# Attention core and gated convolution: x turned a pair later from two buffers, bulk loads held back, three convolution blocks on VectorE

**Profiler page.** One profiled execution on the slowest core, in us unless ns is written; L12 is line 12 of the kernel. 1 busy time (PEld: TensorE's weight loads), 2 busy tenths in 40 slices (PEclk: granted clock), 3 DMA queues, 4 the chain that ended last, 5 costly groups with the idle time before them and its releaser, 6 DMA issues.

```text
span 519.6 us, 13578 instructions
## 1 busy us (share of the span) xinstructions
PE 497.4 (96%) x5610; PEld 425.2 (82%) x5610; DVE 304.3 (59%) x492; ACT 261.9 (50%) x450; POOL 222.2 (43%) x224
## 2 busy tenths in 40 slices
PE   6999999999979999999999999999999999999993
PEld 6889898989879997678888788888887777888872
DVE  4788888899866664386506568222465669322231
ACT  2666666767676313554626575222545758322320
POOL 3079999999999980437620001100010002100001
PEclk9999999999999999999999999999999999999998
DMA  8242544242994000007569499111471886111101
GB/s 280 79 146 75 161 139 145 74 143 77 325 372 165 1 0 2 1 0 244 223 244 343 141 352 340 41 40 48 130 288 38 349 307 245 42 49 50 42 21 45
DMA packets 31360, 75.48 MB, mean 145 GB/s; under 512 B 4159, under 2 KB 4415, under 8 KB 31296
## 3 DMA queue, kind: packets, MB, share of 16 engines
q1 hardware_dynamic: 25600, 60.37, 34.2%
q0 software_dynamic: 3104, 9.46, 4.7%
q10 hardware_dynamic: 2592, 4.74, 3.1%
HBM read 57.46 MB, written 17.55 MB: 144 GB/s over the span
## 4 chain that ended last, share of the span: by engine, by line
PE 63%; POOL 31%; DVE 2%; issue 1%; ACT 1%; POOLq 0%; DVEq 0%
POOL gate L572 18%; POOL tap L568 10%; PE turn L659 10%; PE turn L660 10%; PE turn L661 10%; PE num_ps L659 7%; PE num_ps L661 6%; PE num_ps L660 6%; PE pair_ps L878 3%; POOL gate L568 3%; PE turn L871 2%; PE kv_ps L923 1%; PE kv_ps L902 1%; PE kv_ps L769 1%; DVE shifted L1212 1%
## 5 line engine op out<-in xcount | busy, mean ns | idle before, releaser
L572 POOL TENSOR_TENSOR gate<-gate,tap 128x576 f32<-128x576 f32 x64 | 92.9, 1452 | 5.3
L616 POOL DMA_INDIRECT out_rows<-o_sb,meta_cur x18 | 18.7, 1039 | 143.7 <-DVE o_sb L1441 143.7
L1426 DVE TENSOR_TENSOR h_t<-pair_ps,h_t 128x512 fp32r<-128x512 f32 x36 | 24.9, 692 | 92.0 <-ACT h_t L1167 91.9
L659 PE MATMUL turn<-wts,h_t 128*128 128x512 f32 x144 | 60.2, 418 | 0.0
L659 PE MATMUL num_ps<-wts,y_t 128*128 128x512 f32 x144 | 59.6, 414 | 0.1
L660 PE MATMUL turn<-wts,h_t 128*128 128x512 f32 x144 | 57.0, 396 | 0.0
L1160 ACT ACTIVATE h_sb<-num_ps 128x512 f32<-128x512 f32 x36 | 21.6, 599 | 70.3 <-PE num_ps L661 70.3
L660 PE MATMUL num_ps<-wts,y_t 128*128 128x512 f32 x144 | 57.0, 396 | 0.0
L661 PE MATMUL turn<-wts,h_t 128*128 128x512 f32 x144 | 56.9, 395 | 0.0
L661 PE MATMUL num_ps<-wts,y_t 128*128 128x512 f32 x144 | 56.9, 395 | 0.0
L568 POOL TENSOR_SCALAR tap<-x_t,conv_sb 128x576 f32<-128x576 f32 x64 | 54.8, 856 | 0.0
(11 more groups left out here) (209 smaller groups left out, 1108.3 us busy)
## 6 DMA issues: line engine op xcount, KB each, us to landing
ring<-in_w SPq DMA_DIRECT2D x36, 512.0 KB, 6.8
stage<-in_w SPq DMA_DIRECT2D x28, 512.0 KB, 7.1
kq_t<-in_kq SPq DMA_DIRECT2D x15, 576.0 KB, 4.5
sorted_rows<-padrow SPq DMA_DIRECT2D x9, 771.0 KB, 13.9
v_sb<-in_v_aug SPq DMA_DIRECT2D x16, 325.0 KB, 2.9
ysl<-sorted_rows ACTq DMA_DIRECT2D x18, 257.0 KB, 2.7
wout_t<-in_w_out_t SPq DMA_DIRECT2D x1, 1024.0 KB, 8.7
wval_sb<-in_w_val SPq DMA_DIRECT2D x1, 1024.0 KB, 8.0
```

What stands on the lines that cost most here:

```text
L572: nc.gpsimd.tensor_tensor(g, g, tap[:, t % 2, :], ALU.add).then_inc(conv_step, 1)
L659: nc.tensor.matmul(dst, x[0], w[0], start=first, stop=False)
L1426: V.tensor_tensor(parts[1], proj_ps[half][:], parts[0].bitcast(F32), ALU.subtract).then_inc(ht_ok, 1)
```

**Timings so far.**

| what | before |
|---|---|
| time, median of 3 runs (range) | 521.81 us (521.01 to 522.91) |
| time of the profiled execution | 521.37 us |
| its span | 519.6 us |
| TensorE busy | 497.4 us (96%) |
| VectorE, ScalarE, GpSimd busy | 304.3, 261.9, 222.2 us |
| convolution on GpSimd, adds and products (L572, L568) | 92.9 and 54.8 us |
| first value product starts | 152.72 us |
| multiplication by the gate, L1277, 32 of them | first at 154.7 us, last at 205.6 us, 0.457 us each |
| copy of a transposed x out of PSUM, L1023 and two of L1029 | 0.59 and 0.42 us |

**Task.**

```python
def phi(x):                                   # attention with a feature map; 4 batches, 8 heads, 576 tokens
    proj = einsum('bhsd,df->bhsf', x, w_phi)
    proj = proj - max(abs(proj), axis=-1, keepdims=True)
    return concatenate([exp(proj), exp(-proj)], axis=-1)
q_p, k_p = phi(q), phi(k)
kv, z = einsum('bhsf,bhsd->bhfd', k_p, v), sum(k_p, axis=2)
x = einsum('bhsf,bhfd->bhsd', q_p, kv) / (einsum('bhsf,bhf->bhs', q_p, z)[..., None] + 1e-06)

# x as [4, 576, 512]; causal convolution of 5 taps per channel
gate_pre = sum(conv_w[k] * xp[:, k:k + S, :] for k in range(5))
gated = sigmoid(gate_pre) * (x @ w_val)
y = gated @ w_out
...                                           # routing of 2304 tokens to 8 experts, relu(y @ w1[e]) @ w2[e]
```

**Change tried.** x has two buffers, and step n transposes and copies out x of pair n - 2, not n - 1; x of pair 14 follows the loop, x of pair 15 the second value product, as before. GpSimd convolves pairs 0 to 12; VectorE convolves pairs 13, 14 and 15, five operations each, one behind each of the first five gate multiplications of batches 0, 1 and 2. SyncE waits for the first value product before it issues w_out and what follows it.

```diff
@@ -104,7 +104,7 @@
     a0 = base + SLOT
     kq_t = place("kq_t", [P, 2, 2, S], F32, a0)
     v_sb = place("v_sb", [P, 2, VW], F32, spot["kq_t"])
-    xo = place("xo", [P, (FULL + 1) * P], F32, spot["v_sb"])
+    xo = place("xo", [P, 2, (FULL + 1) * P], F32, spot["v_sb"])
     kvz = place("kvz", [P, 2, 2, KVW], F32, spot["xo"])
     wogt = place("wogt", [P, P], F32, spot["kvz"])
     q_phi = place("q_phi", [P, 2, G, P], F32, spot["wogt"])
@@ -247,6 +247,7 @@
         den_ok = sem("den_ok")
         normed = sem("normed")
         conv_step = sem("conv_step")
+        conv_own = sem("conv_own")
         woutt_in = sem("woutt_in")
         wog_made = sem("wog_made")
         wog_ok = sem("wog_ok")
@@ -302,11 +303,12 @@
         few_o_ok = sem("few_o_ok")
         few_out = sem("few_out")
 
-        ALL_TURNS = TURNS * PAIRS + 1
+        ALL_TURNS = TURNS * PAIRS + 2
+        OWN = 3
 
         def x_turned(n):
 
-            return TURNS * n + 4 if n + 1 < PAIRS else ALL_TURNS
+            return TURNS * (n + 3) if n + 2 < PAIRS else TURNS * PAIRS + n + 3 - PAIRS
 
         CONSTS = 23
         PADT = 3
@@ -436,7 +438,7 @@
                         sp.wait_ge(w_lo, i - STAGES + 1)
                 elif i < 2 * CPU + RING:
                     if q == STAGES:
-                        sp.wait_ge(conv_step, (2 * TAPS - 1) * PAIRS)
+                        sp.wait_ge(conv_step, (2 * TAPS - 1) * (PAIRS - OWN))
                         sp.wait_ge(arrived, TT)
                     if q == RING - 1:
                         sp.wait_ge(few_turned, FEWT)
@@ -474,7 +476,7 @@
                 load_v(Step(0, n), n % 2, True)
                 if n == LATE_WVAL:
                     sp.dma_start(wval_sb[:], w_val.rearrange("(c p) n -> p c n", p=P)).then_inc(wval_in, 16)
-            sp.wait_ge(wog_made, 1)
+            sp.wait_ge(val_ok, 1)
             sp.dma_start(wout_sb[:], w_out.rearrange("(c p) n -> p c n", p=P)).then_inc(wout_in, 16)
             for i in range(STAGES):
                 load_chunk(i)
@@ -530,7 +532,7 @@
                                     pattern=[[-1, P]], channel_multiplier=1))
             for h in range(2):
                 rows = slice(h * HALF, (h + 1) * HALF)
-                chain(nc.gpsimd.memset(xo[rows, FULL * P + (1 - h) * HALF:FULL * P + (2 - h) * HALF], 0.0))
+                chain(nc.gpsimd.memset(xo[rows, :, FULL * P + (1 - h) * HALF:FULL * P + (2 - h) * HALF], 0.0))
             chain(nc.gpsimd.memset(padrow[:, 0:C], 0.0))
             chain(nc.gpsimd.memset(padrow[:, C + 1:ROW], 0.0))
             chain(nc.gpsimd.iota(padrow[:, C:C + 1].bitcast(I32), pattern=[[0, 1]], base=TOK,
@@ -558,7 +560,7 @@
 
             pool.wait_ge(convw_in, 16)
             done = 0
-            for n in range(PAIRS):
+            for n in range(PAIRS - OWN):
                 b, c = n // CT, n % CT
                 pool.wait_ge(turn_read, x_turned(n))
                 g = gate[:, c, b * S:(b + 1) * S]
@@ -647,7 +649,7 @@
 
                 pe.wait_ge(normed, n.times(1, 1))
                 for s in range(FULL + 1):
-                    ins = turn_halves(xo[:, s * P:(s + 1) * P], s * HALF)
+                    ins = turn_halves(xo[:, n.k % 2, s * P:(s + 1) * P], s * HALF)
                 return ins
 
             def turn_mixed(n):
@@ -740,8 +742,8 @@
                 if left >= 1:
                     project_q(n + 1)
                 banks_free(n, 1)
-                if not first:
-                    turn_x(n + (-1))
+                if n.k >= 2:
+                    turn_x(n + (-2))
                 turn_mixed(n).then_inc(turned, 1)
                 if left >= 2:
                     project_mixed(n + 2)
@@ -794,6 +796,8 @@
                                   [xs[b % 2][:, j, c, h * SH:(h + 1) * SH] for j in range(2)], c == 0, c == CT - 1)
                 ins.then_inc(val_ok, 1)
 
+            banks_free(Step(0, PAIRS), 0)
+            turn_x(Step(0, PAIRS - 2)).then_inc(turned, 1)
             pe.wait_ge(wv_lo, CT)
             pe.wait_ge(shifted_ok, PROJ * PAIRS)
             for b in range(B):
@@ -801,7 +805,7 @@
                 for i in range(2 * CT):
                     val(b, i)
                     if b == 0 and i == 1:
-                        banks_free(Step(0, PAIRS), 0)
+                        banks_free(Step(0, PAIRS), 1)
                         turn_x(Step(0, PAIRS - 1)).then_inc(turned, 1)
             pe.wait_ge(gated_ok, B * 2 * CT)
 
@@ -1045,9 +1049,9 @@
                     act.wait_ge(wog_made, 1)
                     nc.scalar.copy(wogt[:], num_ps[:, 0, 0:P]).then_inc(wog_ok, 1)
                 act.wait_ge(turned, n.times(TURNS, 2))
-                if not first:
-                    read_x(n + (-1))
-                    read_x_mixed(n + (-1))
+                if n.k >= 2:
+                    read_x(n + (-2))
+                    read_x_mixed(n + (-2))
                 exp_q_mixed(n).then_inc(turn_read, 1)
                 if first:
                     act.wait_ge(wog_made, 2)
@@ -1073,10 +1077,15 @@
 
 
             def sigmoid(b):
-                act.wait_ge(conv_step, (2 * TAPS - 1) * CT * (b + 1))
+                act.wait_ge(conv_step, (2 * TAPS - 1) * min(CT * (b + 1), PAIRS - OWN))
+                if b == B - 1:
+                    act.wait_ge(conv_own, TAPS * OWN)
                 g = gate[:, :, b * S:(b + 1) * S]
                 nc.scalar.activation(g, g, ACT.Sigmoid).then_inc(sig_ok, 1)
 
+            act.wait_ge(turned, ALL_TURNS - 1)
+            read_x(Step(0, PAIRS - 2))
+            read_x_mixed(Step(0, PAIRS - 2)).then_inc(turn_read, 1)
             sigmoid(0)
             act.wait_ge(turned, ALL_TURNS)
             read_x(Step(0, PAIRS - 1))
@@ -1223,11 +1232,11 @@
                 nc.vector.reciprocal(rden[:], rden[:]).then_inc(den_ok, 1)
                 dve.wait_ge(den_ok, n.times(3, 3))
                 for h in range(2):
-                    nc.vector.tensor_tensor(xo[:, 0:FULL * P].rearrange("p (s h d) -> p h s d", h=2, d=D)[:, h], full[:, h, :, 0:D],
+                    nc.vector.tensor_tensor(xo[:, n.k % 2, 0:FULL * P].rearrange("p (s h d) -> p h s d", h=2, d=D)[:, h], full[:, h, :, 0:D],
                                             rden[:, h * FULL:(h + 1) * FULL].unsqueeze(2).to_broadcast([P, FULL, D]), ALU.mult)
                 for h in range(2):
                     rows = slice(h * HALF, (h + 1) * HALF)
-                    ins = nc.vector.tensor_scalar(xo[rows, FULL * P + h * HALF:FULL * P + (h + 1) * HALF], mixed[rows, 0:D],
+                    ins = nc.vector.tensor_scalar(xo[rows, n.k % 2, FULL * P + h * HALF:FULL * P + (h + 1) * HALF], mixed[rows, 0:D],
                                                   rden[rows, MIX:G], None, ALU.mult)
                 ins.then_inc(normed, 1)
 
@@ -1268,6 +1277,22 @@
                     rest_of_x(0, c) if what == "x" else rest_of_wval(c)
             normalise(Step(0, PAIRS - 1))
 
+            def conv_tap(i):
+
+                n, t = PAIRS - OWN + i // TAPS, i % TAPS
+                b, c = n // CT, n % CT
+                g, src = gate[:, c, b * S:(b + 1) * S], x_t[:, c, b, t:t + S]
+                if t == 0:
+                    dve.wait_ge(turn_read, x_turned(n))
+                    ins = nc.vector.tensor_scalar(g, src, conv_sb[:, c, 0:1], None, ALU.mult)
+                else:
+                    dve.wait_ge(conv_own, i)
+                    ins = nc.vector.scalar_tensor_tensor(out=g, in0=src, scalar=conv_sb[:, c, t:t + 1], in1=g,
+                                                         op0=ALU.mult, op1=ALU.add)
+                ins.then_inc(conv_own, 1)
+
+            assert OWN <= B - 1
+            dve.wait_ge(convw_in, 16)
             for b in range(B):
                 dve.wait_ge(sig_ok, b + 1)
                 for i in range(2 * CT):
@@ -1275,6 +1300,8 @@
                     dve.wait_ge(val_ok, b * 2 * CT + i + 1)
                     g = gate[:, e, b * S + h * SH:b * S + (h + 1) * SH]
                     nc.vector.tensor_tensor(g, proj_ps[h][:, 0:SH], g, ALU.mult).then_inc(gated_ok, 1)
+                    if b < OWN and i < TAPS:
+                        conv_tap(b * TAPS + i)
                     if 0 <= i - 2 < CT:
                         if b + 1 < B:
                             rest_of_x(b + 1, i - 2)
```

**Outcome.** The edit saved 0.64% of the run time.

The changed kernel takes 518.25 us (median of 5 runs, 517.94 to 519.56) against 521.81 us (5 runs, 520.72 to 522.96). The ratio is 0.9936, 95% interval 0.9911 to 0.9961. The profiled execution took 517.96 us, its span is 516.0 us (519.6 before). Each ratio of this study compares a kernel with the kernel before, timed in the same round. The median of the kernel before was 521.81 us here, 522.64 us in the round of experiments 1 to 4 and 521.92 us in that of 5 and 6, so medians of different rounds differ by up to 0.8 us for the same kernel, and differences between rounds are best read from the ratios. One run of the kernel of experiment 3, 526.83 us, over 1.5% above its fastest, is left out of its ratio.

The account below looks back on a forecast made before the run. TensorE was taken to bound the pair loop and value stage, idling only in few waits. From 521.8 us, gains of 8.1 us and costs of 4.5 us gave about 518.2 us, range 514.6 to 521.6.

Parts of the forecast that it names:

- Gaps of TensorE with no releaser: Late in the pair loop, three gaps under full DMA load go as bulk loads move to the value stage: 4.1 us gained.
- The wait for x: In 13 pairs TensorE no longer waits for VectorE to finish x before transposing it: 3.3 of 3.9 us gained.
- GpSimd off the path: TensorE's wait for the last sigmoid goes, since GpSimd ends about 20 us sooner: 0.7 us gained.
- The first sigmoid of the value stage, which comes later: It follows the copy of pair 14's x, so the first gate multiplication is late and the third value product waits: 1.5 us.
- VectorE with five taps in batch 0: Value stage: five more VectorE operations while GpSimd still convolves delay batch 1's low parts, costing 3 us; later batches have room.

Follow-up runs that it names:

- experiments 1 to 4: Changed kernel with GpSimd convolving all blocks (530.55 us), bulk loads early (522.78) or x one pair late (519.45); kernel before with bulk loads held back (522.60).
- 5 and 6: Changed kernel, x one pair late, GpSimd convolving one extra block: 521.14 us; changed kernel, GpSimd making one operation of nine in three blocks: value stage 53.0 us.
- experiment 3: Changed kernel with w_out, the weight chunks and the blank rows issued early, as in the kernel before: 522.78 us, ratio 0.9984.

**Why the prediction was right, and which of its terms were not.**

The kernel went from 521.81 to 518.25 us. **The main cause**: TensorE reached the value stage 9.05 us earlier (143.67 against 152.72 us), and three convolution blocks taken from GpSimd let the end follow; the value stage grew by 5.3 us in turn (58.2 against 52.9 us). With all sixteen blocks back on GpSimd, the kernel with the rest of the change took 530.55 us: TensorE waited 15.0 us in one piece for the last sigmoid. The net gain needs the bulk loads held back: issued early again in the changed kernel they brought back 5.4 us of gaps, and it took 522.78 us, ratio 0.9984 (0.9957 to 1.0011), no longer told apart from the kernel before.

Term by term:

- *Gaps of TensorE with no releaser, a gain of 4.1 us: right in cause, and conditional.* The forecast laid three gaps of TensorE late in the pair loop on DMA engines that moved 376 GB/s of bulk loads. With the loads issued later the gaps vanished, and with the loads issued early in the changed kernel they came back (2.3, 2.0 and 1.1 us at 361 GB/s). In the old kernel, holding the loads back alone gave nothing: 522.60 us, ratio 1.0011 (0.9993 to 1.0030). It started the value stage 3.75 us earlier, and the wait for the last sigmoid grew from 0.7 to 3.3 us.
- *The wait for x, a gain of 3.3 us: mis-sized, and its net worth was not told from nothing.* A pair took 8.72 us before and 8.26 us after (starts of the k projection of twelve pairs, 20.95 to 125.63 and 20.33 to 119.40 us), 0.46 us less, where the rows showed 0.30 us of idle time per wait. The other 0.16 us is overlap that the wait prevents, as the lines below this list show. With x transposed one pair late again, the value stage started 5.4 us later. But the kernel then took 519.45 us, ratio 0.9953 (0.9922 to 0.9984), not told apart from the changed kernel's 0.9936 (0.9911 to 0.9961), with a span of 516.1 against 516.0 us. The prediction did not see that handing x over a pair later also makes GpSimd start 6.8 us later (35.5 against 28.7 us) and stay beside VectorE for longer. How much of the loss is this and how much the later first sigmoid, no run separates.
- *GpSimd off the path, a gain of 0.7 us: the step that was wrong.* The 0.7 us that TensorE waited for the last sigmoid was read as all that GpSimd cost. GpSimd had convolved without a pause until 193 us, so its end was a floor: whatever TensorE won earlier would have become wait. The 0.7 us was the distance to that floor, and moving three blocks was worth 12.3 us with the other parts in place (530.55 - 518.25; 11.8 us by the ratios, and both contain some 2 us that the clock cost after the standstill). The sum came out right since it assumed the gains to count in full, and with three blocks moved they did.
- *The first sigmoid of the value stage, which comes later, a cost of 1.5 us: right, 1.2 us.* It now stands behind the copy of pair 14's x, and the third product waited 1.16 us.
- *VectorE with five taps in batch 0, a cost of 3 us, with room later: right in batch 0, wrong behind it.* Of the 4.8 us that TensorE waited for gate multiplications, 1.2 us are the first sigmoid, 2.5 us two waits in batch 0 (at 155 and 158 us) and 1.1 us one in batch 1, at 171 us, where the forecast saw room. GpSimd had been at work until 170 us. It takes both, the taps and GpSimd beside them. With the taps and GpSimd silent from 137 us (four of five taps of three blocks left out there) the waits fell to 1.2 us and the stage to 53.0 us. With GpSimd at work to the end and no taps on VectorE, TensorE waited only 1.2 us for the first sigmoid before it ran into the wait for the last. In a kernel that had 0.6 us of waits, a block of GpSimd work whose result nobody reads made the stage 2.0 us longer.

The near hit, 518.2 against 518.25 us, is in part luck. The forecast had the value stage start 7.4 us earlier (3.3 + 4.1) and grow by 3.8 us (4.5 less the 0.7 us wait that goes). Measured were 9.05 us earlier and 5.3 us more. Of the 9.05 us, 0.6 come from the start-up, which the change does not touch, 5.6 from twelve pairs of the loop, and 2.8 from its end, where gaps of 4.1 us went and waits of 0.9 and 0.6 us for ScalarE and VectorE came up. Two errors of some 1.5 us went opposite ways.

The traces also say what TensorE lacked in the gaps with no releaser: its next instructions. Matmuls and weight loads counted from the end of one gap to the end of the next come to 253 in the kernel before (127 + 126, then 126 + 127) and to 253 twice in the changed kernel with early loads; between the two short gaps that the changed kernel shows (0.35 and 0.24 us, at 72 and 97 us) they come to 5 times 253. And each of these gaps, in these three kernels, ended 2.3 to 2.5 us after a packet of 16 KB began on the queue that the profile calls "instruction". In the kernel before these packets took 1.0 to 1.1 us at the three gaps, as elsewhere (0.9 to 1.4), so under the bulk loads it was their start that came late; what holds it back no run shows. The Trainium skill ("Runtime: NRT & Kernel Launch", "Instruction fetch mechanics") says that each engine's sequencer fetches its next 16 KiB block of 256 instructions through a DMA queue of its own, and calls the cost mostly hidden. The size of the blocks agrees with the trace; under a full load of the DMA engines the cost was not hidden here. No run changed the fetch by itself; the blocks and the packets are what speaks for it.

What a wait costs beyond its idle time: these are the q projection and the transposition of x behind it, first in the kernel before, then in the changed one (start, duration in us). With the wait of 0.29 us the transposition starts 1.46 us after the projection, without it 1.00 us after, while the projection is still recorded as running.

```profile
59.84 1.16 PE L668 MATMUL pair_ps<-wphi,kq_t 64*128 64x128 f32 x16
61.30 0.52 PE L635 MATMUL turn<-ident,xo 64*128 64x64 f32 x10 [0.29 <-DVE xo L1230]
```

```profile
48.69 1.16 PE L670 MATMUL pair_ps<-wphi,kq_t 64*128 64x128 f32 x16
49.69 0.47 PE L637 MATMUL turn<-ident,xo 64*128 64x64 f32 x10
```

The operations that slow down most are those with both inputs in SBUF, as these lines of VectorE in the changed kernel show (start, duration in us):

```profile
151.81 0.94 DVE L1290 SCALAR_TENSOR_TENSOR gate<-x_t,conv_sb,gate 128x576 f32<-128x576 f32 x1
152.67 1.99 DVE L1262 TENSOR_TENSOR xs<-x_t,xs 128x576 fp32r<-128x576 f32 x1
154.58 0.44 DVE L1302 TENSOR_TENSOR gate<-pair_ps,gate 128x288 f32<-128x288 f32 x1
...
158.92 0.75 DVE L1262 TENSOR_TENSOR xs<-x_t,xs 128x576 fp32r<-128x576 f32 x1
...
174.40 0.74 DVE L1262 TENSOR_TENSOR xs<-x_t,xs 128x576 fp32r<-128x576 f32 x1
175.06 0.45 DVE L1302 TENSOR_TENSOR gate<-pair_ps,gate 128x288 f32<-128x288 f32 x1
```

The low part of x takes up to 1.99 us beside GpSimd and 0.74 us after it has ended; the gate multiplication, with one input in PSUM, takes 0.44 us in both. Not every low part beside GpSimd is slow: at 158.92 us one took 0.75 us, and then it was GpSimd's multiplication, begun at 158.37 us, that took 1.83 us, not the usual 0.75. The first tap of a block, with one input in SBUF and a scalar per channel, took 1.02 and 0.67 us beside GpSimd and 0.51 us where GpSimd was silent. The Trainium skill ("SBUF — State Buffer", "Who interferes with whom") states that a VectorE instruction with two SBUF inputs contends with a GpSimd instruction that reads SBUF, and one with at most one SBUF input does not outside certain modes. The trace agrees for the low parts and the gate multiplications; for the first tap no run tells the mode.

**What to carry to other kernels.**

A short wait for a busy engine off the path is a distance, not a worth: see when that engine ends, and how far it would hold the end if the rest came sooner. Here one part of the change gave nothing by itself and 2.5 to 4.5 us beside the others, so parts are judged both alone and taken out of the whole. And before work is moved to VectorE in a stage, count how long GpSimd will still be reading SBUF there, because a delay of GpSimd's start upstream can cost there what it saved: here the later x won 5.4 us ahead of the value stage and left the time as it was.

**What the runs showed of the hardware that was not expected.**

- After TensorE had stood still for 15.0 us its granted clock was 0.50 for the next 4 us (16 matmuls of 128x288, against 31 in the following 4 us). In the kernel before with the bulk loads held back, a wait of only 3.3 us was followed by a stretch of 4 us at a mean of 0.72; there the last multiplication did not come earlier than before, although the last convolution started 1.2 us earlier (190.4 against 191.6 us):

```profile
190.00:194.00 4.00, 1.23 (x10) 0.99 (x8) 0.01 (x1) 2.17 (x2) 1.72 (x2) 1.00 0.01 2
194.00:198.00 4.00, 3.50 (x19) 3.50 (x20) 1.86 (x4) 2.02 (x4) 0.00 (x0) 0.72 0.02 4
```

- The same bulk load that opened gaps of 1.1 to 2.3 us in the pair loop opened none in the value stage of the changed kernel, where 148 to 160 us ran at 378 GB/s: the only waits there are for VectorE, and from 160 to 164 us, at 375 GB/s, there is none. The value stage issues 8 matmuls per microsecond where the loop issues 25 (x70 and x228 in 9 us), so that 253 instructions last it some 16 us, not 5, by an estimate from these counts and as many weight loads.
- A tap costs VectorE 0.81 us as one fused operation with GpSimd silent; GpSimd takes two, of 0.75 and 1.42 us at the median.
